# Turning gathered rows by 128-token tiles, and a tally of four wide products

### What is the reference?

```python
x = attention(q, k, v, mem_k, mem_v)            # 3072 x 512
logits = x @ w_gate                             # 3072 x 8
for idx in argsort(-logits.flatten()):          # greedy, capacity N // E = 384
    tok, e = idx // E, idx % E
    if assigned[tok] < 0 and counts[e] < cap:
        assigned[tok] = e; counts[e] += 1
for e in range(E):
    mask = assigned == e
    x2[mask] = relu(x[mask] @ w1[e]) @ w2[e]    # F = 1024
# then a second mixture on x2: two experts a token, gate with noise, own w1 and w2
```

### What was edited?

The gathered rows are turned in three groups, one for each tile of 128 tokens (four transposes that fill a PSUM bank of 512 columns), where there were four groups, one for each 128 features (three transposes, 384 columns). Each group waits for its own tile's gather only. In a routing step the first group stands after the sixth vote, where a group stood ahead of that vote and another behind it. ScalarE's and VectorE's copies take 512 columns, three times. The tally takes six token columns in one product, so four products of 96 columns into PSUM in place of 24 of 16, and VectorE's copy of 16 columns becomes a reduction of 96 to 16.

```diff
-        gathered = sem("gathered")
+        gathered = [sem(f"gathered{t}") for t in range(TPE)]
...
-                pe.wait_ge(gathered, 16 * TPE * (e + 1))
+                pe.wait_ge(gathered[t], 16 * (e + 1))
...
-                for t in range(TPE):
-                    last = nc.tensor.transpose(xg_bank(e, kt)[:, t * P:(t + 1) * P], xg[:, t, kt * P:(kt + 1) * P], ident[:])
+                for kt in range(KT):
+                    last = nc.tensor.transpose(xg_bank(e, t)[:, kt * P:(kt + 1) * P], xg[:, t, kt * P:(kt + 1) * P], ident[:])
                 last.then_inc(xg_turned, 1)
...                                              # TensorE, step(n, k, j)
                     count(n, s)
-                    if k is not None and s >= 5:
-                        turn_xg(k, 2 * (s - 5))
+                    if k is not None and s == 6:
+                        turn_xg(k, 1)
...
                     vote(n, s)
                     if k is not None:
...
                         if s >= 5:
-                            turn_xg(k, 2 * (s - 5) + 1)
+                            turn_xg(k, 2 * (s - 5))
...
-                for c in range(COLS):
-                    last = nc.tensor.matmul(tally_ps, ones[:], chosen[:, c, :], start=(c == 0), stop=(c == COLS - 1))
+                for c in range(0, COLS, TALLY):      # TALLY = 6
+                    last = nc.tensor.matmul(tally_ps, ones[:], chosen[:, c:c + TALLY, :].rearrange("p c e -> p (c e)"),
+                                            start=(c == 0), stop=(c + TALLY == COLS))
...                                              # VectorE
-                V.tensor_tensor(xgT[1][:, kt, :], xg_bank(e, kt)[:, 0:CAP], xgT[0][:, kt, :].bitcast(F32), ALU.subtract).then_inc(xg_lo, 1)
+                V.tensor_tensor(xg_tile(1, t), xg_bank(e, t)[:].rearrange("p (k s) -> p k s", k=KT),
+                                xg_tile(0, t).bitcast(F32), ALU.subtract).then_inc(xg_lo, 1)
...                                              # VectorE, step: s == 6 after above; after met; after chosen
-                            xg_low(k, 1)
+                            xg_low(k, 0)
...
-                        if s >= 5:
-                            xg_low(k, 2 * (s - 5))
+                        if s == 6:
+                            xg_low(k, 1)
...
-                    xg_low(k, 3)
+                    xg_low(k, 2)
                     w_low(k, CH, 1)
                 dve.wait_ge(tally_up, n + 1)
-                link(V.tensor_copy(tally[:], tally_ps))
+                link(V.tensor_reduce(tally[:], tally_ps.rearrange("p (c e) -> p e c", c=TALLY), AX.X, ALU.add))
```

More of the change, by code:

```diff
@@ L52, in build @@
     CH = 4
+    TALLY = 6
     NT = B * BLOCKS
@@ L375, in _ @@
                 if e:
-                    pool.wait_ge(xg_turned, e * KT)
+                    pool.wait_ge(xg_turned, e * TPE)
                 for c in range(e * TPE, (e + 1) * TPE):
@@ L380, in _ @@
                                             in_offset=bass.IndirectOffsetOnAxis(ap=token_of[:, c:c + 1], axis=0),
-                                            bounds_check=N - 1, oob_is_err=False).then_inc(gathered, 16)
+                                            bounds_check=N - 1, oob_is_err=False).then_inc(gathered[c % TPE], 16)
                 for c in range(e * TPE, (e + 1) * TPE):
@@ L533, in build, with xg_bank, xg_tile @@
         FC = F // CH
-        def xg_bank(e, kt):
-            return bank[kt % 2] if isinstance(e, int) and e == E - 2 else bank[0]
+        def xg_bank(e, t):
+            return bank[t % 2] if isinstance(e, int) and e == E - 2 else bank[0]
+        def xg_tile(part, t):
+            return xgT[part][:, :, t * P:(t + 1) * P]
         def x2_bank(j, pair):
@@ L699, in _ @@
             PASSES = ((0, 0), (0, 1), (1, 0))
-            counts, votes_ps, tally_ps, ranks_ps = (bank[7][0:BINS, 0:E], bank[7][:, BINS:BINS + E], bank[7][:, 64:64 + 2 * E],
-                                                    bank[7][:, 80:80 + 2 * COLS])
+            counts, votes_ps, tally_ps, ranks_ps = (bank[7][0:BINS, 0:E], bank[7][:, BINS:BINS + E], bank[7][:, 64:64 + 2 * E * TALLY],
+                                                    bank[7][:, 192:192 + 2 * COLS])
             def count(n, s):
@@ L719, in vote, with turn_xg @@
                 nc.tensor.matmul(votes_ps, digit_unit[0:bins, s, :], met[0:bins, :], start=True, stop=True).then_inc(votes_up, 1)
-            def turn_xg(e, kt):
-                pe.wait_ge(gathered, 16 * TPE * (e + 1))
-                if isinstance(e, int) and e == E - 2 and kt:
-                    pe.wait_ge(xg_lo, e * KT + kt - 1)
-                    if kt == 1:
+            def turn_xg(e, t):
+                pe.wait_ge(gathered[t], 16 * (e + 1))
+                if isinstance(e, int) and e == E - 2 and t:
+                    pe.wait_ge(xg_lo, e * TPE + t - 1)
+                    if t == 1:
                         pe.wait_ge(yT_copied, (e - 1) * TPE + 2)
-                elif not (isinstance(e, int) and e == 0 and kt == 0):
-                    pe.wait_ge(xg_lo, e * KT + kt)
-                for t in range(TPE):
-                    last = nc.tensor.transpose(xg_bank(e, kt)[:, t * P:(t + 1) * P], xg[:, t, kt * P:(kt + 1) * P], ident[:])
+                elif not (isinstance(e, int) and e == 0 and t == 0):
+                    pe.wait_ge(xg_lo, e * TPE + t)
+                for kt in range(KT):
+                    last = nc.tensor.transpose(xg_bank(e, t)[:, kt * P:(kt + 1) * P], xg[:, t, kt * P:(kt + 1) * P], ident[:])
                 last.then_inc(xg_turned, 1)
@@ L736, in turn_y @@
                 if isinstance(e, int) and e == E - 3 and t == 2:
-                    pe.wait_ge(xg_lo, (E - 1) * KT)
+                    pe.wait_ge(xg_lo, (E - 2) * TPE + 2)
                 pe.wait_ge(y_done, e * TPE + t + 1)
@@ L756, in hidden @@
                 if f == 0:
-                    pe.wait_ge(xg_lo, (e + 1) * KT)
+                    pe.wait_ge(xg_lo, (e + 1) * TPE)
                 if not (first and f < 2):
@@ L879, in step_seventh @@
                 combine(j, 20, 21)
[L880 to L883, removed]
+                for t in range(TPE):
+                    turn_xg(k, t)
+                    combine(j, 21 + t, 22 + t)
                 hidden(k, 0)
@@ L905, in step_eighth @@
                 combine(j, 14, 17)
-                turn_xg(k, 3)
                 gate_y(j, 0, k)
@@ L1216, in row_hots, with xg_low @@
                                 iota_rows[:, part, :], ALU.is_equal).then_inc(hot_up, 1)
-            def xg_low(e, kt):
-                dve.wait_ge(xg_hi, e * KT + kt + 1)
-                V.tensor_tensor(xgT[1][:, kt, :], xg_bank(e, kt)[:, 0:CAP], xgT[0][:, kt, :].bitcast(F32), ALU.subtract).then_inc(xg_lo, 1)
+            def xg_low(e, t):
+                dve.wait_ge(xg_hi, e * TPE + t + 1)
+                V.tensor_tensor(xg_tile(1, t), xg_bank(e, t)[:].rearrange("p (k s) -> p k s", k=KT),
+                                xg_tile(0, t).bitcast(F32), ALU.subtract).then_inc(xg_lo, 1)
             def s1_low(e, f):
@@ L1483, in step_seventh @@
                 w_low(k, 3, 1)
-                for kt in range(KT):
-                    xg_low(k, kt)
+                for t in range(TPE):
+                    xg_low(k, t)
                 taken_tiles(k + 1)
@@ L1748, in _, with xg_high @@
             copy_logits(NT - 1)
-            def xg_high(e, kt):
-                act.wait_ge(xg_turned, e * KT + kt + 1)
-                nc.scalar.copy(xgT[0][:, kt, :], xg_bank(e, kt)[:, 0:CAP]).then_inc(xg_hi, 1)
+            def xg_high(e, t):
+                act.wait_ge(xg_turned, e * TPE + t + 1)
+                nc.scalar.copy(xg_tile(0, t), xg_bank(e, t)[:].rearrange("p (k s) -> p k s", k=KT)).then_inc(xg_hi, 1)
             def s1_high(e, f):
@@ L1810, in step @@
                     xg_high(k, 0)
-                    xg_high(k, 1)
                 if j is not None:
@@ L1814, in step @@
                 if k is not None:
-                    xg_high(k, 2)
+                    xg_high(k, 1)
                 if j is not None:
@@ L1818, in step @@
                 if k is not None:
-                    xg_high(k, 3)
+                    xg_high(k, 2)
                     w_high(k, CH, 1)
```

### Where does the old version spend its time?

How to read it: one execution, slowest core, us unless ns; L and a number is a source line. 1 busy time by engine, 2 the same in 40 slices (tenths; PEclk the granted TensorE clock), 3 DMA queues, 4 the chain that set the end, 5 groups by cost and what they waited for, 6 DMA issues and landing times.

```text
span 1331.2 us, 27839 instructions
## 1 busy us (share of the span) xinstructions
PE 1235.2 (93%) x9680; PEld 1098.5 (83%) x9680; DVE 915.5 (69%) x1826; ACT 574.6 (43%) x1232; POOL 285.4 (21%) x346
## 2 busy tenths in 40 slices
PE   6999982399999999999999999999999999999997
PEld 6888872287787887888898998999999899999986
DVE  4777766897877877764697666666666666666662
ACT  4666650133332333434424444545544444554441
POOL 4000000202202012030114242323324232332422
PEclk9999995599999999999999999999999999999998
DMA  8887744433332442454306134232343523234210
GB/s 144 168 167 166 166 107 171 145 132 98 113 119 63 136 132 72 142 159 151 94 30 209 56 92 139 62 113 96 123 135 99 167 69 113 97 121 140 87 42 13
DMA packets 174298, 154.65 MB, mean 116 GB/s; under 512 B 105117, under 2 KB 137885, under 8 KB 174240
## 3 DMA queue, kind: packets, MB, share of 16 engines
q1 hardware_dynamic: 151552, 102.83, 27.7%
q0 software_dynamic: 16128, 44.56, 11.0%
q10 hardware_dynamic: 6560, 6.49, 1.4%
HBM read 206.13 MB, written 33.75 MB: 180 GB/s over the span
## 4 chain that ended last, share of the span: by engine, by line
PE 37%; issue 37%; DVE 10%; POOL 9%; DMA 4%; ACT 2%; POOLq 1%; DVEq 0%; SPq 0%; ACTq 0%
PE bank L766 7%; PE bank L786 7%; DMA out<-result,token_now 3%; PE bank L642 3%; POOL partial L421 3%; POOL out L431 3%; PE bank L651 2%; PE bank L630 2%; POOL held L401 2%; PE bank L1000 2%; PE bank L666 2%; POOL x L405 2%; PE bank L712 2%; PE bank L1027 2%; PE bank L730 2%
## 5 line engine op out<-in xcount | busy, mean ns | idle before, releaser
L569 DVE TENSOR_TENSOR w_part<-w_sb,w_part 128x1024 fp32r<-128x1024 f32 x280 | 341.7, 1224 | 100.1 <-ACT w_part L563 92.2
L563 ACT CAST w_part<-w_sb 128x1024 fp32r<-128x1024 f32 x280 | 290.6, 1046 | 209.0 <-PE bank L1027 153.9
L1000 PEld LDWEIGHTS bank<-x2T,w_part 128*128 128x128 f32 x2688 | 326.3, 192 | 4.4 <-DVE x2T L1557 1.4
L1000 PE MATMUL bank<-x2T,w_part 128*128 128x256 f32 x2688 | 327.9, 283 | 1.6 <-DVE x2T L1557 1.1
L1027 PE MATMUL bank<-w_part,h2T 128*128 128x512 f32 x1344 | 312.6, 391 | 0.0
L1027 PEld LDWEIGHTS bank<-w_part,h2T 128*128 128x128 f32 x1344 | 250.1, 188 | 51.0
L786 PE MATMUL bank<-w_part,hT 128*128 128x512 f32 x576 | 159.6, 415 | 3.7 <-DVE w_part L569 3.7
L766 PE MATMUL bank<-xgT,w_part 128*128 128x384 f32 x768 | 146.2, 343 | 1.2 <-DVE xgT L1221 1.2
L1915 ACT ACTIVATE h2T<-bank 128x512 fp32r<-128x512 f32 x112 | 66.9, 598 | 176.4 <-PE bank L1000 154.9
L379 POOL DMA_INDIRECT xg<-x_dram,token_of x24 | 29.5, 1231 | 521.7 <-DVE token_of L1256 281.2
L766 PEld LDWEIGHTS bank<-xgT,w_part 128*128 128x128 f32 x768 | 133.5, 190 | 2.8 <-DVE xgT L1221 1.4
(11 more groups left out here) (281 smaller groups left out, 1310.9 us busy)
## 6 DMA issues: line engine op xcount, KB each, us to landing
w_sb<-in_moe_w SPq DMA_DIRECT2D x280, 512.0 KB
k_in<-in_k SPq DMA_DIRECT2D x32, 240.0 KB
v_in<-in_v SPq DMA_DIRECT2D x32, 240.0 KB
q_in<-in_q SPq DMA_DIRECT2D x32, 192.0 KB
x_dram<-x_sb SPq DMA_DIRECT2D x32, 192.0 KB, 3.0
out<-zeros SPq DMA_DIRECT2D x1, 6144.0 KB, 19.7
y_dram<-y_sb ACTq DMA_DIRECT2D x24, 256.0 KB, 2.0
x<-y_dram,slot_now POOLq DMA_INDIRECT x56
```

Source lines behind the costliest of these rows:

```text
L563: scalar.copy(split_part(0, c), raw_part(c)).then_inc(hi_ready[c], 1)
L569: nc.vector.tensor_tensor(split_part(1, c), raw_part(c), split_part(0, c).bitcast(F32), ALU.subtract).then_inc(lo_ready[c], 1)
L1000: last = nc.tensor.matmul(bank[2 + g % 2][:, at:at + TILE], w1_part[a][:, kt, f * P:(f + 1) * P], x2T[b][:, kt, :], start=(f % 2 == 0 and ...
```

### How long did it take before?

| | before |
|---|---|
| median of 3 runs | 1335.63 us |
| the profiled execution | 1333.03 us, span 1331.2 us |
| TensorE busy, share of the span | 1235.2 us, 93% |
| VectorE busy | 915.5 us, 69% |
| ScalarE busy | 574.6 us, 43% |
| GpSimd busy | 285.4 us, 21% |

### What was expected?

It took in-order, almost full TensorE to bound the routing rounds, VectorE the stretch from last vote to `tied`. Six rounds at 1.9 - 0.25 (9.9 us), plus 1 and 0.5, were called 11, less 1.5: 1326.1 us, range 1320 to 1332.

### Did it help?

The edit hardly moved the run time (-0.27%).

| | before | after |
|---|---|---|
| median of 20 runs each | 1334.86 us | 1331.65 us |
| lowest to highest | 1333.07 to 1339.21 | 1328.53 to 1334.48 |
| profiled execution, its span | 1333.03, 1331.2 | 1333.03, 1331.3 |

The ratio is 0.9973, 95% interval 0.9965 to 0.998: faster by 3.2 us, a third of the 9.5 us that were forecast, and just inside the forecast range, since 1320 to 1332 us hold 1331.65. So stretches of them are compared, not their ends.

The account below looks back on a forecast made before the run.

Parts of the forecast that it names:

- The late `met` at the sixth digit: Routing rounds with gathers: TensorE held by the wait for all three gathers, vote about 1.1 us late; this should go.
- The second group's wait for the only bank: Sixth digit of each round with gathers: 0.79 us waiting for VectorE to empty the bank goes, counted as 0.9 us.
- a fourth transpose: Ahead of the last vote of each round with gathers: it costs 0.15 us, taken off the two waits' gain.
- VectorE sets the pace from the last vote to `tied`: End of each round: TensorE's tally saving becomes a longer wait; wider remainder (about 0.14 us) and reduction (about 0.1) cost 0.25.
- The first two rounds' tallies: First rounds, with no expert work: the shorter tally gains about 0.5 us each, 1 us together.
- The last two experts, with one group less: Last two experts: one transpose group less gains perhaps 0.5 us.
- waits that move elsewhere: Whole kernel: 1.5 us taken off the 11 us sum, for waits that turn up at other places.

### Why was the prediction wrong in size, though right in its direction?

The kernel was forecast 9.5 us faster and came out 3.2 us faster (ratio 0.9973, interval 0.9965 to 0.998). A round of the routing has seven digits; at each, TensorE counts, VectorE compares the count (`met`) and TensorE spreads the digit (the vote).

**The main cause of the measured outcome.** The gain there is comes from the turning by token tiles, which takes one wait of TensorE per round away, the 0.79 us in which the second group of transposes waited for the only PSUM bank; with the new turning and the old tally the kernel takes 1329.02 us against 1335.34 of before in the same set of runs. With the new tally alone it takes 1336.79 us, ratio 1.0008 (0.9999 to 1.0017), which is no gain. The larger part of the forecast did not come because the idle time ahead of the sixth vote, VectorE's 1.91 us and TensorE's 0.77 us, had nothing to do with the turned rows or their gathers. It is a hold-up of the count's result that comes with GpSimd's small gathers of the gate noise, and the change leaves them where they were: 2.02 us of VectorE and 1.15 us of TensorE in the profile after. With these gathers issued behind the turning the kernel after takes 1321.8 us, and the same edit to the kernel before gives 1323.75 us (ratios 0.9895 and 0.9922).

**Step by step.**

- *The late `met` at the sixth digit was read as TensorE held by the wait for all three row gathers, worth 1.1 us a round.* This is the step that failed. From the fifth `met` to the sixth it took 5.72 us before and 5.84 after: nothing gained, 0.1 lost. Nor was TensorE's wait 1.1 us there: that was the longest of all its waits ahead of a vote, and the one at the sixth was 0.74 to 0.77 us; it grew to 1.07 to 1.17, since the moved transposes no longer fill a part of it. The term was also counted for six rounds, but the second round has no such idle time. The proof that the wait was innocent is the kernel before with only the noise gathers late: it still waits for all three row gathers ahead of that vote, and `met` follows the fifth after 4.04 us with 0.25 us idle. Rows that could have warned stood in the same timeline of before. The transposes that had the wait started at 471.05 us, right behind the count and with no idle time. And VectorE's `met` waits for the count, which stands *ahead* of the turning in TensorE's order, and a wait behind a product does not hold back that product's result, as the run with 0.25 us shows. ScalarE, which waits for the turning, was released at 472.91, 0.05 us after `met`, though the two results were recorded 0.5 us apart:

```profile
472.91 0.48 ACT L1753 CAST xgT<-bank 128x384 fp32r<-128x384 f32 x1 [1.62 <-PE bank L730]
```

  Two results let go at once point at something outside both. The Trainium skill, page "Perfetto Trace Analysis", section "Tensor Engine Instruction (MATMUL, LD_WEIGHTS)", says that the end of a product in a profile is an estimate, and that its semaphore update goes out once PSUM has acknowledged the write. The trace agrees that a recorded end is no proof: the count is recorded as ended at 468.41 us in the kernel after, and `met` starts only at 470.25.

- *The second group's wait for the only bank, 0.79 us, goes, and a fourth transpose costs 0.15.* The wait went. At the full clock the time from the sixth `met` to the seventh fell from 4.31 to 3.51 us (third round of each), 0.80 us where about 0.9 was forecast, and TensorE's waits for the emptied bank from 6.7 to 2.2 us.

- *VectorE sets the pace from the last vote to `tied`, so the shorter tally gains nothing there and the longer operations cost 0.25 us a round.* This holds, in size too. The stretch from the seventh `met` to `tied` grew by 0.34 us (8.63 to 8.97 us); 0.12 of it lie ahead of VectorE's reading of the last vote (2.76 to 2.88 us after the seventh `met`), where the fourth transpose stands, which the forecast had counted apart with 0.15. That leaves 0.22 us. One copy of the remainder takes 0.69 us where it took 0.56, and the reduction 0.25 us where the copy took 0.17. The new turning alone has 8.90 us, the new tally alone 8.71. What TensorE saves at the tally does become waits: 0.5 us more for `tied` in all, and a new one of 2.8 us for ScalarE's `y_sb`.

- *The first two rounds' tallies gain 0.5 us each.* The first round gained 0.23 us in all: four products take 0.34 us for 0.77, but from the seventh `met` to `tied` only 5.46 us for 5.68. The second round gained nothing by it: with the new tally alone it took 48.36 us for 47.77.

- *The last two experts, with one group less, gain 0.5 us.* From the last `met` to the first product of the second mixture's experts it took 129.98 us before and 130.03 after. Of these the stretch to `tied` grew by the 0.34 us above, so the rest became 0.3 us shorter.

- *The parts were added up to 11 us, and 1.5 us were taken off for waits that move elsewhere.* The parts as written give 11.4 us, which makes 9.9 us and not 9.5; this is a slip without weight.

- *TensorE's clock was not in the sum.* It fell to half (1.2 GHz) behind the sixth vote in four rounds of before's profile and in three of after's. In these rounds TensorE idled 0.77 us ahead of the sixth vote in before and 1.07 to 1.17 us in after, and the clock fell behind some of these stretches and not behind others of the same length. A fall costs 1.45 us (54.05 against 52.60 us for two rounds of after). So the hold-up is worth more than its own idle time. Runs of one kernel differ by several us, those of after from 1328.53 us at a mean granted clock of 0.966 to 1334.48 at 0.963; how much of that is the number of falls is not shown.

**The sum as it should have been.** A round with two experts at work gains 0.80 us from the sixth `met` to the seventh and loses 0.34 behind that and 0.12 ahead of it, which leaves 0.34 us at the same clock. For five such rounds that is 1.7 us, with 0.23 in the first and 0.89 in the second round (47.77 to 46.88 us), 2.8 us in all, and 0.3 for the last two experts, which comes close to the measured 3.2. Whole rounds bear it out roughly: the third, at the full clock in both, gained 0.39 us (52.74 to 52.35), the fourth, with a fall in both, nothing (54.07). In the two profiles the stretch from the first `met` to the last shrank by 4.1 us (327.08 to 322.99), one fall of the clock fewer included. The last part, from the first product of the second mixture's experts to the end, which the change does not touch, took 668.1 us in one and 671.7 in the other. Two things make up most of the 3.6 us: TensorE waits 2.80 us for a gather of rows where it waited 1.12, and behind that wait its clock falls to half in the profile of after alone (a fall in the rounds cost 1.45 us). Over the eight profiled kernels the last part takes 668.1 to 669.3 us in the four whose clock stays up at that wait and 670.8 to 671.7 us in the four where it falls. With one profile of each kernel this is taken as scatter; that the change plays no part in it is not shown.

**The same change without the hold-up.** With the noise gathers late on both sides, rounds of 51.8 us become rounds of 51.3, and 0.9922 becomes 0.9895. The intervals, 0.9908 to 0.9936 and 0.9879 to 0.991, only just overlap, and each ratio is to the runs of before in its own set. So the change is worth about as much without the hold-up as with it, which fits that the two have nothing to do with each other; some of the 0.5 us a round is the 0.2 us that the old tally loses when noise gathers are issued beside it.

**What stays open.** The new turning alone (0.9939 to 0.9964) comes out a little below the whole change (0.9965 to 0.998), more than the 0.07 us a round between their traces give; moving the gate products, with unchanged rounds, did the same. Different odds for the clock to fall would do it: the profile of the new turning alone has two falls in the rounds and none in the last part, that of the whole change three and one. One profile of each cannot show it. Nor was it tried what of a noise gather holds a result up: how it is issued, its 128 small rows of 8 numbers, or their landing. It takes something besides, for other results of TensorE came at once while such gathers were under way: ScalarE took transposes 0.04 us after their recorded end, 0.71 us behind a noise gather's issue, and in the second round of the kernel with the new tally alone 0.04 us after it, 1.32 us behind one. The results that came late all followed 24 small products closely, those of the count or of the old tally. That is a hint; no run changed it.

### What carries over to other kernels?

When an engine starts late on a result that was recorded as done, compare every engine that was released at that moment, and ask which wait stands ahead of the result in the producer's order; one behind it cannot be the cause. Then move the suspect, a gather for instance, to another moment while all else stays: one such run separates what two timelines show together. Small gathers that nobody needs soon are worth moving to where no short chain of results between engines is running (it was worth about 10 us here, 0.9973 to 0.9895), and an idle stretch of TensorE is to be priced with the clock that may fall behind it.

### What did the runs show of the hardware that was not expected?

- While gathers of 128 rows of 8 float32 numbers, issued by GpSimd, are under way, a result of TensorE can reach the other engines late. `met` came 2.60 us after the start of the count instead of 0.80, and was released 1.97 us after the last gather's issue, or 1.86 after the second's when the third was moved. Not every result is held: one was taken 0.04 us after its recorded end, 0.71 us behind such a gather's issue. Behind the row gathers, 128 rows of 512 numbers, no late result was seen: in the kernel after ScalarE took transposes 0.04 us after their recorded end (463.65 and 463.69 us), 1.20 us behind a row gather's issue.
- The clock of TensorE can fall from 2.4 to 1.2 GHz behind 1.15 us of idle time that follows 24 small products and three of 512 columns, and did so in three of five rounds with nearly the same schedule; in the kernel before it fell behind 0.77 us, in four of five. Six products of 512 columns then took 2.74 us instead of 1.64.
